# Four causal experts taken in pairs, with float32 scores in the two row halves of the array

### What is the reference?

```python
B, S, D = x.shape            # 2, 768, 512; E = 4 experts, Hd = 64
logits = x @ w_gate          # top 2 of 4 experts, softmax over the two
for e in range(E):
    q = x @ wq[e]            # [B, 768, 64]
    k = x @ wk[e]
    v = x @ wv[e]
    scores = scale * (q @ k.transpose(0, 2, 1))
    scores = np.where(causal, -1000000000.0, scores)
    a = softmax(scores)      # written out in the reference
    ye = a @ v @ wo[e]
    out += weight_of_expert_e_per_token * ye
```

### What does the change do?

The experts are taken in pairs ("duos", four in all over both batches) instead of one by one.

- A projection now holds the keys of two experts, or the queries of two experts, in the two row halves. ScalarE copies keys as float32 with one instruction, VectorE queries with one; the high and low parts of both are no longer made.
- Scores are float32 matmuls of 64 rows, one expert in each row half, without accumulation.
- Projections no longer stand in one stretch per batch: those of the next duo, and the values of the next batch, stand between scores, turns and sums of the present one. Banks 0 to 3 are shared by scores and projections.
- Turned blocks of one expert of the duo are always copied by ScalarE, those of the other by VectorE, in six groups of three or four blocks; the sums go in three parts.
- The first four of the gated stage's `up_v` products stand in the last duo, in banks 0 to 3.

```diff
+TURNED = ((0, 3), (3, 6), (6, 10), (10, 14), (14, 18), (18, BLOCKS))
+LAST_TURN = (0, 0, 1, 2, 4, 5)
+TURN_N = len(TURNED)
+TURN_BANKS, SUM_BANKS = (4, 5), (6, 7)
+SUMMED = ((0, 6), (6, 10), (10, BLOCKS))
+
+SCORE_N = [(128, 1), (256, 1), (384, 1), (512, 1), (320, 2), (384, 2)]
+SCORE_BANKS = ((0, 2), (1, 3), (0, 2), (1, 3), (0, 2), (0, 2))
+FIRST_DUO_BANKS = ((0, 2), (1, 3), (1, 3), (1, 3), (0, 2), (0, 2))
+
+PROJECTIONS = (("k", 0, 0), ("q", 0, 0), ("k", 0, 1), ("q", 0, 1),
+               ("v", 0, 0), ("v", 0, 1), ("v", 0, 2), ("v", 0, 3), ("v", 0, 4), ("v", 0, 5), ("k", 1, 0), ("q", 1, 0),
+               ("k", 1, 1), ("q", 1, 1), ("k", 2, 0), ("q", 2, 0),
+               ("k", 2, 1), ("q", 2, 1), ("v", 1, 0), ("v", 1, 1), ("v", 1, 2), ("v", 1, 3), ("v", 1, 4), ("v", 1, 5), ("k", 3, 0), ("q", 3, 0),
+               ("k", 3, 1), ("q", 3, 1))
+PROJECT_BANKS = (0, 2, 1, 3, 0, 2, 0, 2, 0, 2, 0, 1, 1, 3, 0, 0, 1, 3, 0, 2, 0, 2, 0, 1, 2, 3, 1, 3)
...
-EARLY_PROJ = (4, 0)
...
-V_BANK, U_BANK, MIX_BANK, DOWN_BANK = 2, 0, 4, 6
+V_BANK, U_BANK, MIX_BANK, DOWN_BANK = 0, 2, 4, 6
+EARLY_V = 4
...
-            eqH, eqL = sb("eqH", [P, E, S], F32R, st), sb("eqL", [P, E, S], F32R, st)
-            ekS = sb("ekS", [P, E, S], F32R, st)
-            Pb = [sb(f"Pb{t}", [P, (t + 1) * P], F32, st) for t in range(DEPTH)]
+            eK = [sb(f"eK{i}", [P, S], F32, st) for i in range(DUOS)]
+            eQ = [sb(f"eQ{i}", [P, S], F32, st) for i in range(DUOS)]
+            Pb = [[sb(f"Pb{e}_{t}", [P, (t + 1) * P], F32, st) for t in range(T)] for e in range(2)]
...
-            def take_projection(b, n):
-
-                kind, j, g = PROJ_ORDER[n]
-                act.wait_ge(s_["projected"], PROJ * b + n + 1)
-                c, bank = slice(g * G3 * P, (g + 1) * G3 * P), PROJ_BANKS[n]
-                if kind == "v":
-                    nc.scalar.activation(vg[:, j, :], banks[:, bank, 0:VG], ACT.Copy).then_inc(s_["proj_high"], 1)
-                else:
-
-                    keys, queries = banks[0:D, bank, 0:G3 * P], banks[D:P, bank, 0:G3 * P]
-                    nc.scalar.activation(ekS[0:D, j, c], keys, ACT.Copy)
-                    nc.scalar.activation(eqH[0:D, j, c], queries, ACT.Copy)
-                    nc.scalar.activation(eqH[D:P, j, c], queries, ACT.Copy).then_inc(s_["proj_high"], 1)
...
+            def take_keys(n, g):
+                m = PROJECTED["k", n, g]
+                wait("projected", m)
+                wait("e_scored", T * (n - 1))
+                nc.scalar.activation(eK[n % DUOS][:, g * HALF:(g + 1) * HALF], banks[:, PROJECT_BANKS[m - 1], 0:HALF], ACT.Copy)\
+                    .then_inc(s_["keys_in"], 1)
...
-            def projection_low(b, n):
-
-                kind, j, g = PROJ_ORDER[n]
-                if kind == "kq":
-                    dve.wait_ge(s_["proj_high"], PROJ * b + n + 1)
-                    c, bank = slice(g * G3 * P, (g + 1) * G3 * P), PROJ_BANKS[n]
-                    keys, queries = banks[0:D, bank, 0:G3 * P], banks[D:P, bank, 0:G3 * P]
-                    nc.vector.tensor_tensor(ekS[D:P, j, c], keys, ekS[0:D, j, c].bitcast(F32), ALU.subtract)
-                    for half in (slice(0, D), slice(D, P)):
-                        last = nc.vector.tensor_tensor(eqL[half, j, c], queries, eqH[D:P, j, c].bitcast(F32), ALU.subtract)
-                    last.then_inc(s_["proj_low"], 1)
...
+            def take_queries(n, g):
+                m = PROJECTED["q", n, g]
+                wait("projected", m)
+                wait("e_scored", T * (n - 1))
+                nc.vector.tensor_copy(eQ[n % DUOS][:, g * HALF:(g + 1) * HALF], banks[:, PROJECT_BANKS[m - 1], 0:HALF]).then_inc(s_["queries_in"], 1)
+
+            def mask_tile_of_duo(n, t):
+                wait("e_scored", T * n + t + 1)
+                w, (cols, k) = (t + 1) * P, SCORE_N[t]
+                for e in range(2):
+                    wait("e_turned", turned(n - 1, LAST_TURN[t], e) if n else 0)
+                    bank = (FIRST_DUO_BANKS if n == 0 else SCORE_BANKS)[t][e]
+                    if k == 2:
+                        o, i0, m = Pb[e][t][:, :], banks[:, bank:bank + 2, 0:cols], causal[:, S - w:]
+                        o, m = o.rearrange("p (k c) -> p k c", k=2), m.rearrange("p (k c) -> p k c", k=2)
+                    else:
+                        o, i0, m = Pb[e][t][:, :], banks[:, bank, 0:w], causal[:, S - w:]
+                    nc.vector.tensor_tensor_reduce(out=o, in0=i0, in1=m, scale=-SCALE, scalar=3.0e38, op0=ALU.add, op1=ALU.min,
+                                                   accum_out=NM[:, e, t:t + 1]).then_inc(s_["e_masked"], 1)
...
-            def score_causal(b, n):
-                e, t = divmod(n, T)
-                wait("e_masked", E * T * b + max(n - CAUSAL_BACK[t] + 1, 0))
-                cols, k = CAUSAL_N[t]
+            def score(n, t):
+                wait("keys_in", 2 * n + t // G3 + 1)
+                wait("queries_in", 2 * n + t // G3 + 1)
+                cols, k = SCORE_N[t]
                 for i in range(k):
-                    for q, first_ in ((eqH, True), (eqL, False)):
-                        last = nc.tensor.matmul(banks[:, CAUSAL_BANK[t] + i, 0:cols], q[:, e, t * P:(t + 1) * P],
-                                                ekS[:, e, i * cols:(i + 1) * cols], start=first_, stop=not first_)
+                    for e in range(2):
+                        half, bank = slice(e * D, (e + 1) * D), (FIRST_DUO_BANKS if n == 0 else SCORE_BANKS)[t][e] + i
+                        last = nc.tensor.matmul(banks[:, bank, 0:cols], eQ[n % DUOS][half, t * P:(t + 1) * P],
+                                                eK[n % DUOS][half, i * cols:(i + 1) * cols], start=True, stop=True)
                 last.then_inc(s_["e_scored"], 1)
...
+            def turn(n, g):
+                first_block, end = TURNED[g]
+                for e in range(2):
+                    wait("e_expd", masked(n, BLOCK_OF[end - 1][0], e))
+                    if g:
+                        wait("e_dve_in" if e else "e_act_in", TURN_N * n + g)
+                    elif n:
+                        wait("scale_in_dve" if e else "scale_in_act", n)
+                    else:
+                        wait("turned_in_dve" if e else "turned_in_act", STEPS)
+                    for i in range(first_block, end):
+                        t, j = BLOCK_OF[i]
+                        last = nc.tensor.transpose(banks[:, TURN_BANKS[e], (i - first_block) * P:(i - first_block + 1) * P],
+                                                   Pb[e][t][:, j * P:(j + 1) * P], ident[:, :])
+                    last.then_inc(s_["e_turned"], 1)
...
-            for b in range(B):
-                kq_done = (PROJ - 2 * PROJ_V) * b
-                for n in range(EARLY_PROJ[b], PROJ):
-                    project(b, n)
-                    if n >= SCORES_FROM:
-                        wait("proj_low", kq_done + n - SCORES_FROM + 2)
-                        score_causal(b, n - SCORES_FROM)
-                for k, item in enumerate(ITEMS):
-                    turn_item(b, k)
-                    if item in ENDS:
-                        for ahead in range(scored_after(ENDS[item] - 1) + 1, scored_after(ENDS[item]) + 1):
-                            score_causal(b, ahead)
-                    if item in (("p", 1, 5), ("p", 3, 5)):
-                        weigh_duo(b, item[1] // 2, False)
-                    if item == ("p", 2, 1):
-                        weigh_duo(b, 0, True)
-                wait("e_masked", E * T * (b + 1))
-                weigh_duo(b, 1, True)
...
+            wait("e_masked", masked(0, 5, 1))
+            score(1, 0)
+            score(1, 1)
+            turn_scale(0)
+            weigh(0, 2)
+            wait("e_masked", masked(1, 0, 1))
+            score(1, 2)
+            project("k", 1, 1, "e_masked", masked(1, 1, 0))
+            project("q", 1, 1, "e_masked", masked(1, 1, 1))
+            turn(1, 0)
+            score(1, 3)
+            project("k", 2, 0, "e_masked", masked(1, 2, 0))
+            turn(1, 1)
+            wait("e_masked", masked(1, 3, 1))
+            wait("keys_in", 5)
+            score(1, 4)
+            turn(1, 2)
+            weigh(1, 0)
+            wait("e_masked", masked(1, 4, 1))
+            score(1, 5)
+            weigh(1, 1)
+            turn(1, 3)
+            project("q", 2, 0, "e_masked", masked(1, 5, 0))
+            turn(1, 4)
+            turn(1, 5)
...
+            score(3, 5)
+            weigh(3, 1)
+            turn(3, 3)
+            up_v(0)
+            turn(3, 4)
+            up_v(1)
+            turn(3, 5)
+            up_v(2)
+            up_v(3)
+            turn_scale(3)
+            weigh(3, 2)
+
+            for n in range(EARLY_V, T):
```

More of the change, by code:

```diff
@@ L75, with masked, turned @@
 A_BLOCKS = 2 * T - 1
[L77 to L112, removed]
+BLOCK_OF = [(t, j) for t in range(T) for j in range(t + 1)]
+def masked(n, t, e):
+    return 2 * T * n + 2 * t + e + 1
```

(157 more changed lines are left out.)

444 lines of the change are left out of this document (249 added, 195 removed).

### What does the profiler show before the change?

One profiled execution on the slowest core, in us unless ns is written; L12 is line 12 of the kernel. 1 busy time (PEld: TensorE's weight loads), 2 busy tenths in 40 slices (PEclk: granted clock), 3 DMA queues, 4 the chain that ended last, 5 costly groups with the idle time before them and its releaser, 6 DMA issues.

```text
span 369.0 us, 6861 instructions
## 1 busy us (share of the span) xinstructions
PE 348.4 (94%) x2504; PEld 293.6 (80%) x2504; DVE 208.7 (57%) x603; ACT 179.1 (49%) x492; POOL 108.8 (29%) x128
## 2 busy tenths in 40 slices
PE   4799999999899998989999898999999999999996
PEld 2476666666589986769998677889998889999885
DVE  2684777777607888752788874694559300155200
ACT  4263777777625696643669664462125213211111
POOL 5630676654406051510000277666003000000000
PEclk9899999999999999999999999999999999999999
DMA  8721665664232000000000032401000111000021
GB/s 288 297 89 36 210 185 193 203 207 117 67 102 60 0 2 0 3 3 0 2 0 2 1 88 67 148 16 42 2 1 0 59 57 57 2 0 0 31 85 58
DMA packets 13665, 25.63 MB, mean 69 GB/s; under 512 B 1632, under 2 KB 5824, under 8 KB 13632
## 3 DMA queue, kind: packets, MB, share of 16 engines
q1 hardware_dynamic: 13632, 25.20, 21.3%
HBM read 22.00 MB, written 3.19 MB: 68 GB/s over the span
## 4 chain that ended last, share of the span: by engine, by line
PE 80%; DVE 8%; issue 3%; DMA 3%; POOL 2%; ACT 2%; SPq 0%; DVEq 0%; ACTq 0%
PE banks L1200 14%; PE banks L983 11%; PE banks L985 11%; PE banks L984 11%; PE banks L1047 6%; PE banks L1005 6%; PE banks L1019 6%; PE banks L1145 4%; PE banks L1164 4%; PE banks L1105 3%; PE banks L1121 3%; DVE Pb L811 3%; DMA w_in_raw<-in_w_in 2%; PE banks L1055 2%; DVE PTE L821 1%
## 5 line engine op out<-in xcount | busy, mean ns | idle before, releaser
L503 ACT ACTIVATE Pa<-Pa,NMa 128x260 f32<-128x260 f32 (+1 forms) x96 | 46.3, 484 | 26.2 <-DVE NMa L683 26.1
L683 DVE CUSTOM_DVE_ANT_0 Pa<-banks,win 128x260 f32<-128x260 f32 (+1 forms) x96 | 33.9, 401 | 10.4 <-PE banks L1005 10.4
L950 DVE SCALAR_TENSOR_TENSOR G<-banks,g_col,b_row 128x384 f32<-128x384 f32 x16 | 9.9, 618 | 51.4 <-PE banks L1200 50.5
L1121 PE MATMUL banks<-ident,Pb 128*128 128x128 f32 x168 | 28.6, 283 | 7.2 <-DVE PTE L821 3.6
L562 ACT ACTIVATE Pb<-Pb,NM 128x128 f32<-128x128 f32 (+5 forms) x48 | 31.7, 663 | 6.7 <-DVE NM L811 6.2
L1200 PE MATMUL banks<-w_sgL,vnH 128*128 128x384 f32 x96 | 32.4, 338 | 0.0
L1005 PE MATMUL banks<-kd,qd 64*128 64x260 f32 (+1 forms) x192 | 27.6, 409 | 4.9 <-DMA qd<-in_qT 4.9
L1121 PEld LDWEIGHTS banks<-ident,Pb 128*128 128x128 f32 x168 | 18.9, 140 | 15.2 <-DVE PTE L821 6.6
L811 DVE CUSTOM_DVE_ANT_0 Pb<-banks,causal 128x128 f32<-128x128 f32 (+5 forms) x48 | 28.8, 619 | 3.2 <-PE banks L1105 2.5
L627 ACT ACTIVATE gH<-G 128x384 fp32r<-128x384 f32 x16 | 8.4, 526 | 43.6 <-DVE G L953 43.6
L1019 PEld LDWEIGHTS banks<-ident,Pa 128*128 128x128 f32 x176 | 19.2, 143 | 10.0 <-issue 5.1
(11 more groups left out here) (157 smaller groups left out, 926.8 us busy)
## 6 DMA issues: line engine op xcount, KB each, us to landing
kd<-in_kT SPq DMA_DIRECT2D x8, 396.0 KB, 4.1
qd<-in_qT SPq DMA_DIRECT2D x8, 384.0 KB, 5.0
va<-in_v SPq DMA_DIRECT2D x8, 384.0 KB, 3.5
R<-inverses SPq DMA_DIRECT2D x16, 192.0 KB, 3.4
out<-O SPq DMA_DIRECT2D x12, 256.0 KB, 2.0
raw<-in_w_sgT SPq DMA_DIRECT2D x9, 256.0 KB, 2.7
w_in_raw<-in_w_in SPq DMA_DIRECT2D x2, 1024.0 KB, 9.1
raw<-in_w_b SPq DMA_DIRECT2D x8, 193.0 KB, 3.4
```

The lines of the kernel that those rows point to most:

```text
L503: nc.scalar.activation(Pa[s][:, h, t, a:WIN], Pa[s][:, h, t, a:WIN], ACT.Exp, bias=NMa[:, s, h, t:t + 1], scale=-1.0, accum_out=RSa[:, s, ...
L683: nc.vector.tensor_tensor_reduce(out=Pa[s][:, h, t, a:WIN], in0=banks[:, 2 * u + h, 0:WIN - a], in1=m[:, :], scale=-SCALE, scalar=3.0e38, ...
L1121: last = nc.tensor.transpose(banks[:, TURN_BANKS[k % 2], j * P:(j + 1) * P], Pb[n % DEPTH][:, (j0 + j) * P:(j0 + j + 1) * P], ident[:, :])
```

### What were the times without the change?

| | |
|---|---|
| time, median of 3 | 373.19 us (370.72 to 374.85) |
| profiled execution | 370.84 us, span 369.0 us |
| TensorE busy (matmuls) | 348.4 us, 94% of the span |
| VectorE, ScalarE, GpSimd busy | 208.7, 179.1, 108.8 us |
| chain that ended last | PE 80%, DVE 8%, issue 3%, DMA 3%, POOL 2%, ACT 2% |
| clock granted to TensorE | 0.99 to 1.00 in each stretch, full speed |

### Faster or slower?

The kernel now needs 0.81% more time.

The changed kernel takes 376.29 us (median of 16 runs, 373.57 to 378.63) against 372.93 us before (median of 16 runs, 370.72 to 374.85). The ratio is 1.0081, with a 95% interval from 1.0059 to 1.0102: 0.8% slower. The profiled executions are 6.1 us apart in span (375.1 and 369.0 us), more than the medians' 3.4 us; 1.5 us of that lie ahead of the expert stage, whose first projection starts at 103.18 us and not at 101.65, behind the same code.

What follows compares the result with a forecast made beforehand. TensorE's stream sets the expert stage's time, except behind score tiles, where VectorE and ScalarE bound it. Gains of 3 (idle time filled less new waits), 2 (scores) and 1 make about 6 us less: 367.5 us, range 361.5 to 373.

Steps and rivals of the forecast that it cites:

- VectorE and ScalarE are the bound: Expert stage, behind the score tiles: between 128 and 144 us PE was busy 14.11 us, VectorE 14.29, ScalarE 13.34.
- 9.1 us of TensorE's idle time: Expert stage, 96 to 242 us: PE idled 9.1 us, and most of it can be filled.
- 6 us come back as new waits: At each duo's end the turned scale waits for exponentials, inverse and GpSimd's spread: about 1.5 us for each of four.
- a gain of 3 us: Expert stage: what 9.1 us of idle time leaves after 6 us of new waits, about 3 us.
- the forecast's 18 and 15 us: Copies of projected keys and queries: about 18 us less work for VectorE and 15 us less for ScalarE.
- Scores save 2 us: TensorE's scores: 25 us for all before and 22 to 24 us after, a saving of 2 us.
- The early value products save 2 us, of which 1 to 2 return: Four products fill holes in the last duo, perhaps 2 us; 1 to 2 return where token mixing waits for normalised values.
- The rival that I named, 377 us: Four score banks shared with projections: duos wait for wide tiles' masks, float32 scores overlap less; chance of over 1% slower 0.11.

Runs made afterwards that it cites:

- the run with the filler: Changed kernel with 18 float32 turns of the identity that nobody reads put in TensorE's first wait for the scale: 375.07 us, ratio 1.007 to the kernel before.

### Why was the prediction wrong?

The forecast was 367.5 us, 6 us less than before, with a range that ended at 373 us; measured were 376.29 against 372.93 us, 0.8% slower. The main cause: at the end of each pair of experts TensorE turns the scale before the pair's last sum, and in the first three of the four pairs it now had too little other work to cover GpSimd's spread of that scale. It waited 2.48, 0.48 and 1.51 us (4.5 us in all), with 1.7 us of half clock behind the longest wait. With these turns alone moved later, behind the sum in two of the pairs and behind a score tile and a projection in the third, the time was 372.03 us beside 371.99 us of the kernel before (ratio 1.0012), where the change as made has 1.0081.

- **"VectorE and ScalarE are the bound", so their relief fills 9.1 us of TensorE's idle time, of which 6 us come back as new waits.** This is the step that failed. The waits for the scale were foreseen as about 6 us and measured 4.5. But the forecast took nearly all 9.1 us of idle time for recoverable, of which only 6.9 us were waits inside the stage up to its last sum, and credited the difference as a gain of 3 us. Those waits went from 6.9 to 6.1 us, a gain of 0.8. Much of the work that was taken away had stood beside the projections, where TensorE was never idle: from 168 to 192 us of the kernel before it was busy for 24.00 of 24.00 us, so removing work there could fill nothing. The relief itself was larger than the forecast's 18 and 15 us: 20.7 us on VectorE and 18.6 on ScalarE (the instruction times that it cites add up to about 22 and 19). The other waits in the stage did shrink, from 6.9 to 1.6 us, but what is left is a tight chain: with 20.9 us of copies of no use put on ScalarE and 28.9 us of such work on VectorE, in blocks behind the projections, the kernel took 405.5 us, 30 us more, though VectorE was busy for only 56% of that stage.
- **A path that the forecast left out.** It counted TensorE's idle time wherever it stood. In all eight profiles the end of the kernel follows one chain: the last scores; then the last masks, exponentials and inverse; GpSimd's last spread and, behind it, its split of `w_sg`; `rstd`; the normalised values; token mixing. From the last scores to the last spread it took 4.4 us before and 5.8 us in each version of the changed kernel, as two wide tiles stand there and not one, and a wider copy ahead of the inverse. From the spread to the first high part of the values it is 11.3 to 11.8 us in every one, from there to the mixing 12.0 us where no half clock fell on the `up_u` products, and from the mixing to the end 119.8 us. With the scale turned later, the last scores ended 1.2 us earlier than in the kernel before, counted from the first expert projection, and those 1.4 us more took that back. The chain through `RI`, GpSimd's `yS` and `w_sg`, DMA and `rstd`, 225 to 237 us, already stood in the trace of the kernel before, and I had left it unread.
- **Scores save 2 us.** Right in kind, and too small: TensorE spent 22.4 us on them after 26.0 before, 3.6 us less. One 64-row float32 matmul per expert is two instructions, those of the two row halves overlap, and a tile of two experts replaces two tiles of two fp32r matmuls each.
- **The early value products save 2 us, of which 1 to 2 return.** Neither a saving nor a loss was measured. With them behind the last sum again the ratio was 1.0103 (1.0075 to 1.013), beside 1.0081 (1.0059 to 1.0102) with them early. Products done earlier by TensorE don't move the chain above. Nor could ScalarE start on them, as the changed kernel has its first GELU wait for the last sum; the function-table load of 1.28 us, which the kernel before had beside its last sum, then came behind it. By the trace an earlier start alone would give little: GpSimd was busy until 241.96 us, and the statistics that `rstd` needs were there at 241.80. I estimate 0.2 us, as the first high part came 1.4 us behind the first `rstd` here, and 1.2 us where the statistics had come long before. When two products and the last scale were moved behind the last sum, on top of the late turns, the kernel got no faster (ratio 1.0048, and 1.0012 without that).
- **What no term of the sum held.** First, the finer interleaving costs TensorE itself: projections took 1.2 us more, turns 0.5, sums and `up` products, the half clock taken out, 1.1 together, 2.8 us in all and most of the scores' gain. Second, the half clock. It added 1.7 us to one sum and 1.6 us to the products behind the last sum; the latter lie beside the chain of the values and did not move the mixing, which stayed at 12.0 us.
- **The rival that I named, 377 us.** Its time was close, by luck, as its reason was wrong. It had each pair wait for the masks of the wide tiles at the four score banks, and float32 scores overlap less than in attention. TensorE's waits for masks were 0.4 us, and 768 columns of two experts took 1.49 us, per column no more than the 1.08 us of 520 columns in attention.

The profiles differ by 4.5 us in the stage and the medians by 3.4 us in all. Of the 16 runs of the changed kernel, seven had a mean granted clock of 0.980 to 0.986 and took 376.2 to 377.8 us; three had 0.995, the clock of the kernel before in its profile, and took 373.8 to 375.5 us, in the middle 375.3. So I estimate that 2.4 of the 3.4 us are there without any half clock, and about 1 us is the clock's. Three runs are few for that. Filling the first wait with turns of no use removed the stretch in the profile, but the ratio, 1.007 (1.0036 to 1.0104), didn't resolve the difference.

### What carries over to other kernels?

Before work is taken off an engine, look where in time it stood: beside a stretch in which the bounding engine is always busy, its removal fills no wait, and a low busy share afterwards isn't slack where the engines hand one tile to each other in a chain. Where a long helper operation (here GpSimd's 1.5 us spread) ends a stage, put TensorE's last independent block between its trigger and its use; three moved calls were worth 0.7% here. Follow the chain of waits past the edge of the stage before crediting work that is moved ahead of it: here the time from the last scale's spread to the end was the same within 0.5 us in five kernels, whatever TensorE had done before.

### What did the runs show of the hardware?

- A wait of TensorE of 2.48 us, in a stretch where it was busy for 7.26 of 10.10 us, was followed by 3.5 us at a granted clock of 0.51, that is by 1.2 GHz in place of 2.4 for nearly all of it. 44 matmuls took 4.29 us there, and 2.62 us at full clock. With 2.19 us of turns in the wait the clock stayed at full speed. The Trainium skill, in "TensorE: Matmul & The Clock Gate", section "HAM oscillation — how this bites in real kernels", says that work behind a wait can start at the throttled clock when the wait lets the gate close; the trace agrees, with a shorter wait than in the page's example (about 3 to 5 us). Not every such wait was followed by a stretch: one of 2.04 us behind the last sum was in the changed kernel, and was not in the run with the filler.
- TensorE's clock added to a delay by other engines: with 20.9 us of work added to ScalarE and 28.9 us to VectorE, the stage's mean granted clock fell from 0.99 to 0.90, and more than a third of the 30 us lost were not waits.
- fp32r matmuls of 384 columns went by every 0.175 us in long runs and of 260 columns every 0.12 us; the first one behind float32 turns or scores took 0.26 to 0.29 us (384 columns) and 0.20 to 0.22 us (260) to the next start. The changed kernel has 12 such places in its projections, about 0.1 us each, which is their 1.2 us.
- A load of ScalarE's function table, 1.28 us, cost nothing beside a sum of TensorE (kernel before, at 229.21 us) and made up most of TensorE's wait of 2.04 us where the first GELU was held until the sum's end (changed kernel, at 238.78 us).
